# Sink attention and two MLPs on one core: q of block 1 split by ACT and DVE, sink values moved behind block 2's splits, five PSUM banks for block 0's scores, fewer matmuls of zeros

## The chip, the cores and the metric

The kernel runs on one core of a Trainium2 chip. The metric is the device time in microseconds, the median of several executions. One further execution was taken with the hardware profiler; all rows below are from it. Engines: PE is TensorE (PEld its weight loads), DVE VectorE, ACT ScalarE, POOL GpSimd; SP only issues DMAs.

## The reference

Attention over 2 batches, 8 heads, 768 positions, head size 64: each query sees the first 4 positions (the sinks) and the last 128 positions up to itself. Then two MLPs over the 1536 tokens of width 512.

```python
scores = scale * q @ k.T                      # scale = 1/8
keep = (pos_k < 4) | ((0 <= pos_q - pos_k) & (pos_q - pos_k < 128))
a = exp(where(keep, scores, -1e9) - rowmax); a = a / (a.sum() + 1e-9)
x = (a @ v) as [1536, 512]
h = x @ w_in;  P = a0 + a1 h + a2 h^2 + a3 h^3;  Q = 1 + |b0 h| + |b1| h^2
x = (P / (Q + 1e-6)) @ w_out                  # MLP 1, 2048 hidden
h = max(x @ w_in2, 0);  out = (h * h) @ w_out2
```

## The kernel before

All products are made of two-part float32: an operand is split into a rounded part "hi" and the rest "lo", and PE sums hi·hi, hi·lo and lo·hi. A split is two instructions: a cast (hi), then a subtraction (lo).

**Blocks and slots.** Attention runs over 12 blocks of 128 queries (6 in each batch), a block over 4 slots of two heads each. One loop over slots `s` (block `i`, pair `g`) is written out on PE, ACT and DVE, each with its own order within a slot:

- PE: `scores(s)` for the pair; `turn_p(s-3)` transposes the probabilities of three slots earlier; `weigh_values(s-4)` multiplies them with v; in some slots `turn_x`, `turn_sinks`, `weigh_sinks` as well. In slots 0 to 3 `keep_busy(5)` stands after the scores, five matmuls of a zero tile into bank 2; `keep_busy(18)` stands ahead of slot 0.
- DVE: `mask_scores(s)`, one instruction a head that reads PSUM, adds the mask and takes the row maximum; `normalise` for finished halves of blocks; at slot 6 the lo part of the sink values (`vs_sb`).
- ACT: `copy_turned(s-3)`, then `exp_pair(s)`; at slot 5 the hi part of the sink values.

**Block 0's operands** come in two halves each, cast by ACT (L671) and subtracted by DVE (L816). From block 1 on POOL does both steps: `split_k(i)` (L357, L359), then `split_q(i)` (L366, L368). After block 1's splits POOL makes the sink values, v of the sinks spread over a table in which each head sees only its own rows: two memsets, six selects (L379), two products (L385). From block 2 on it does `split_k(i)`, `split_q(i)` and some tiles of the MLP weights (`split_weights`: L412, L414), up to `2 * (i - 1)` tiles by block `i`, 19 in all by block 11. Tile 19, and those behind it, wait for the end of the attention.

**Order on SP.** SP issues all loads in one queue, in order: block 0's k and q in halves, k and q of block 1, v of block 0, the sink rows of v three times, v of block 1, the coefficients (L299, L300), and then for each block `i` from 2: k and q of block `i` (`load_qk`, L272, L275), v of block `i-1`, and weight tiles by the same rule as POOL. k and q have two buffers each: block `i` is loaded when POOL has split block `i-2`, block 2 when all of block 0 is split.

**PSUM.** Scores of head `h` go to bank `5 + h % 3`, so the pair of a slot waits until the first head of the slot before has been masked. Banks 0, 1 and 4 turn over among the transposes, 2 and 3 hold the outputs; from the end of the attention on 4 to 7 hold the hidden tiles.

**Waits around the change.** `scores` of a block's first pair waits for POOL's split of that block's k and q:

```python
if i > 0 and g == 0:
    pe.wait_ge(k_split, i)
    pe.wait_ge(q_split, i)
if 2 * p + 1 >= S_RING:
    pe.wait_ge(masked, 2 * p + 2 - S_RING)
```

Of the kernel before, what the change touches and what calls it, by code (L numbers as in the profile page):

```python
# [20 lines left out]
def sink_attention_two_mlps(nc: bass.Bass, n_sink, q_f, k_f, v_t, v_sink, w_in_1, w_out_1,  # L21
# [38 lines left out]
    with ctx:  # L60
# [3 lines left out]
        def sem(name):  # L64
            return ctx.enter_context(nc.semaphore(name))
# [64 lines left out]
        first_in = [sem(f"first_in{j}") for j in range(4)]  # L130
        first_cast, first_split = sem("first_cast"), sem("first_split")
        q_cast, q_split = sem("q_cast"), sem("q_split")
        k_cast, k_split = sem("k_cast"), sem("k_split")
        vs_cast, vs_split = sem("vs_cast"), sem("vs_split")
        vs_in = sem("vs_in")
# [59 lines left out]
        def fl(ap):  # L195

            return ap.bitcast(f32)
# [58 lines left out]
        def t_place(kind, k):  # L256

            return T_PLACE[kind, k]

        def s_bank(h):  # L260

            return S_BANK + h % S_RING


        @block.sync
        def _(sp):
            def load_qk(i):
                if i == LOADS:
                    sp.wait_ge(first_split, 4)
                elif i > LOADS:  # L270
                    sp.wait_ge(k_split, i - LOADS)
                sp.dma_start(k_raw[:, i % LOADS], k_f[i]).then_inc(k_in[i % LOADS], 16)  # L272
                if i > LOADS:
                    sp.wait_ge(q_split, i - LOADS)
                sp.dma_start(q_raw[:, i % LOADS], q_f[i]).then_inc(q_in[i % LOADS], 16)  # L275

            def load_v(i):
                b, t = divmod(i, NT)
                if i >= KB - 1:
                    sp.wait_ge(pv_done, PAIRS * (i - KB + 2))  # L280
                sp.dma_start(v_sb[:, i % KB, 0:HEADS, 0:D],
                             v_t[b, t * BLK:(t + 1) * BLK, :].rearrange("p (h d) -> p h d", d=D)).then_inc(v_in[i % KB], 16)

            def load_weights(m, f):
                n = w_tile(m, f)
                if n >= RAWS:
                    sp.wait_ge(w_lo, n - RAWS + 1)
                src = (w_in_1, w_out_1, w_in_2, w_out_2)[m]
                sp.dma_start(raw[:, n % RAWS], src[f, :, :]).then_inc(raw_in[n % RAWS], 16)

            for j in range(4):
                dst, src = ((k_raw, k_f), (q_raw, q_f))[j % 2]
                sp.dma_start(dst[:, 0, HALVES[j // 2]], src[0, :, HALVES[j // 2]]).then_inc(first_in[j], 16)  # L293
            load_qk(1)
            load_v(0)
            for part in range(3):
                sp.dma_start(vs_raw[part * SR:(part + 1) * SR, :, 0:D], v_sink.rearrange("b p d -> p b d")).then_inc(vs_in, 16)
            load_v(1)
            sp.dma_start(coef[:, 0:4], coef_a.partition_broadcast(128)).then_inc(coef_in, 16)  # L299
            sp.dma_start(coef[:, 4:6], coef_b.partition_broadcast(128)).then_inc(coef_in, 16)  # L300
            n = 0
            for i in range(2, NB):
                load_qk(i)
                if i > 2:
                    load_v(i - 1)
                while n < min(FT + FREE, 2 * (i - 1)):
                    load_weights(*W_ORDER[n])
                    n += 1
            load_v(NB - 1)
            for m, f in W_ORDER[n:]:  # L310
                load_weights(m, f)

            for n in range(NC * 4):
                sp.wait_ge(o_copied[n % 4], n // 4 + 1)
                sp.dma_start(out[n * 128:(n + 1) * 128, :], out_tile(n)).then_inc(stored[n % 4], 16)
            for j in range(4):
                sp.wait_ge(stored[j], 16 * NC)
# [3 lines left out]
        def _(pool):  # L321
# [39 lines left out]
            def split_q(i):  # L361
                u = i % QB
                pool.wait_ge(q_in[i % LOADS], loaded(i))
                if i >= QB:
                    pool.wait_ge(scored, PAIRS * (i - QB + 1))
                nc.gpsimd.tensor_scalar(q_hi[:, u], q_raw[:, i % LOADS], 1.0, 0.0, ALU.mult, ALU.add).then_inc(q_cast, 1)  # L366
                pool.wait_ge(q_cast, i)
                nc.gpsimd.tensor_tensor(q_lo[:, u], q_raw[:, i % LOADS], fl(q_hi[:, u]), ALU.subtract).then_inc(q_split, 1)  # L368

            split_k(1)  # L370
            split_q(1)
            nc.gpsimd.memset(vs_raw[:, :, D:VD], 1.0).then_inc(vs_ready, 1)
            nc.gpsimd.memset(own_head[:], 1.0).then_inc(vs_ready, 1)
            n = 2
            for part in range(3):
                rows = slice(part * SR, (part + 1) * SR)
                for base, sign in ((0, 1), (NS - 1, -1)):
                    pool.wait_ge(vs_ready, n)
                    nc.gpsimd.affine_select(out=own_head[rows], in_=own_head[rows], compare_op=ALU.is_ge, fill=0.0, base=base,  # L379
                                            pattern=[[-sign * NS, HEADS]], channel_multiplier=sign).then_inc(vs_ready, 1)  # L380
                    n += 1
            pool.wait_ge(vs_ready, n)
            pool.wait_ge(vs_in, 48)
            for b in range(BATCH):
                nc.gpsimd.tensor_tensor(vs_f[:, b], vs_raw[:, b, :].unsqueeze(1).broadcast_to([3 * SR, HEADS, VD]),  # L385
                                        own_head[:].unsqueeze(2).broadcast_to([3 * SR, HEADS, VD]), ALU.mult).then_inc(vs_ready, 1)
                n += 1
            assert n == VS_STEPS
            def paced(tiles):
                if tiles <= NTILE:  # L390
                    pool.wait_ge(down1, tiles)
# [25 lines left out]
            for i in range(2, NB):  # L417
                split_k(i)
                split_q(i)
                while w < min(FT + FREE, 2 * (i - 1)):  # L420
                    split_weights(*W_ORDER[w])
                    w += 1
            for m, f in W_ORDER[w:]:
# [4 lines left out]
        def _(pe):  # L428
# [4 lines left out]
            def scores(p):  # L433
                i, g = divmod(p, PAIRS)
                blocks, slots, _ = window(i)
                cols = BLK if len(slots) == 1 else SEG
                if i == 0 and g % 2 == 0:
                    pe.wait_ge(first_split, 2 + g)
                if i > 0 and g == 0:
                    pe.wait_ge(k_split, i)  # L440
                    pe.wait_ge(q_split, i)
                if 2 * p + 1 >= S_RING:
                    pe.wait_ge(masked, 2 * p + 2 - S_RING)
                for n, (qq, kk) in enumerate(((q_hi, k_hi), (q_lo, k_hi), (q_hi, k_lo))):
                    for a in range(2):
                        rows = slice(D * a, D * (a + 1))
                        bank = s_bank(2 * p + a)
                        last = nc.tensor.matmul(ps[:, bank, 0:len(slots) * cols].rearrange("p (j k) -> p j k", k=cols),  # L448
                                                qq[rows, i % QB, g, :], kk[rows, blocks, g, 0:cols], start=(n == 0), stop=(n == 2))
                last.then_inc(scored, 1)  # L450
# [9 lines left out]
            def t_bank(kind, k):  # L460
                bank, before = t_place(kind, k)
                if before:
                    t_read(*before)
                return bank

            def turn_p(p):
# [137 lines left out]

            FIRST_UPS = [PAIRS_ALL + 1, PAIRS_ALL + 2, PAIRS_ALL + 4, PAIRS_ALL + 5]
            pe.wait_ge(idle_ready, 1)
            keep_busy(18, O_BANK)
            for s in range(SLOTS):
                i, g = divmod(s, PAIRS)
                if s < PAIRS_ALL:  # L610
                    scores(s)
                if s < 4:
                    keep_busy(5, O_BANK)
                if 3 <= s < PAIRS_ALL + 3:
                    turn_p(s - 3)
                if 4 <= s < PAIRS_ALL + 4:
                    weigh_values(s - 4)
                if s in X_SLOTS:
# [24 lines left out]
        def _(act):  # L643
# [49 lines left out]
            for s in range(SLOTS):  # L693
# [2 lines left out]
                    copy_turned(s - 3)  # L696
                if s < PAIRS_ALL:
                    exp_pair(s)
                if s == PAIRS_ALL + 2:
                    head(0)  # L700
                if g == 0 and i - 1 in FAR:
# [14 lines left out]
                if g == 2 and i - 1 in FAR:  # L716
# [2 lines left out]
                    if k >= 1:  # L719
                        act.wait_ge(o_done, 2 * k)  # L720
                    nc.scalar.activation(pst_sb[:], ps[0:3 * SR, t_place("s", k)[0], 0:BLK], ACT.Copy).then_inc(pst_ready, 1)
                if s == 5:
                    act.wait_ge(vs_ready, VS_STEPS)
                    nc.scalar.activation(vs_sb[:], vs_f[:], ACT.Copy).then_inc(vs_cast, 1)
                if s == 3 * PAIRS:
# [79 lines left out]
        def _(dve):  # L805
# [84 lines left out]
            for s in range(SLOTS):  # L890
# [2 lines left out]
                    normalise(2 * (i - 2))  # L893
                if s < PAIRS_ALL:
                    mask_scores(s)
                if (g == 1 and 2 <= i <= NB) or (g == 0 and i == NB + 1):
                    normalise(2 * (i - 2) + 1)
                if g == 1 and i - 1 in FAR:
# [7 lines left out]
                if s - 1 in X_SLOTS:  # L906
# [2 lines left out]
                    tok = slice(x * BLK, (x + 1) * BLK)  # L909
                    nc.vector.tensor_tensor(x_lo[:, :, tok], ps[:, t_place("x", x)[0], :].rearrange("p (c n) -> p c n", c=KT),  # L910
                                            fl(x_hi[:, :, tok]), ALU.subtract).then_inc(xa_lo, 1)
                if s == 6:

                    dve.wait_ge(vs_cast, 1)
                    rows = slice(2 * SR, 3 * SR)
# [106 lines left out]
```

## Time and profile before

| | us |
|---|---|
| median of 3 runs | 646.59 (646.58 to 647.2) |
| the profiled execution's own time | 643.8 |
| its span, first to last instruction | 642.1 |
| PE busy | 633.6 (99%) |
| DVE, ACT, POOL busy | 386.2, 325.4, 177.0 |

The profiled execution is 2.8 us shorter than the median of the runs, and 1.7 us of it lie outside the span. A busy time of PE counts matmuls from issue to modelled end, so that neighbours overlap.

### The profile page before, as it was taken

Reading aid. Unit: us, or ns where it says so; the run is one execution under the profiler, and the core shown is the slowest. Engines: PE = TensorE matmul, PEld = TensorE weight load, DVE = VectorE, ACT = ScalarE, POOL = GpSimd, SP = SyncE. Lnnn points to the kernel's source line nnn. Section 1 sums busy time; section 2 is a strip of 40 time slices with the busy share of each in tenths; the row PEclk is TensorE's granted clock in tenths of the full one; section 3 lists DMA queues with packets and bytes.
Section 4 is the critical chain, followed back from the end, with each engine's and each line's share of the span. In section 5 each row is a group of like instructions: output and inputs, shape, how many; then the busy total and the mean of one; then the engine's idle time right before and its main releaser. Section 6 shows DMA issues by size and latency. Waiting matters only on the chain.

```text
span 642.1 us, 8757 instructions
## 1 busy us (share of the span) xinstructions
PE 633.6 (99%) x3230; PEld 527.4 (82%) x3230; DVE 386.2 (60%) x744; ACT 325.4 (51%) x592; POOL 177.0 (28%) x190
## 2 busy tenths in 40 slices
PE   9899998999999999999999999999999999999997
PEld 7788887888888888888888888888888888888886
DVE  4656654799997999887999856444332222222222
ACT  5776775688875777666777632222222222222212
POOL 8999971122300000000000468885200000000000
PEclk9999999999999999999999999999999999999999
DMA  7444533021110000000000123331010000010001
GB/s 202 130 147 140 169 112 100 4 63 50 51 33 1 0 2 1 1 1 0 2 0 2 49 69 97 98 99 50 1 65 1 1 0 1 0 67 0 2 0 66
DMA packets 27739, 30.08 MB, mean 47 GB/s; under 512 B 14640, under 2 KB 15152, under 8 KB 27696
## 3 DMA queue, kind: packets, MB, share of 16 engines
q1 hardware_dynamic: 27696, 29.52, 15.0%
q8 instruction: 26, 0.43, 0.3%
q14 instruction: 17, 0.14, 0.1%
HBM read 26.36 MB, written 3.15 MB: 46 GB/s over the span
## 4 chain that ended last, share of the span: by engine, by line
PE 95%; POOL 2%; DVE 2%; DMA 1%; issue 0%; ACT 0%; SPq 0%; POOLq 0%
PE ps L557 40%; PE ps L575 20%; PE ps L597 20%; PE ps L497 6%; PE ps L473 3%; PE ps L448 3%; PE ps L524 1%; DMA k_raw<-in_k_f_dram 1%; POOL q_lo L368 1%; POOL k_lo L359 0%; POOL vs_f L385 0%; DVE x_lo L910 0%; DVE xn L833 0%; SPq L293 0%; PE ps L516 0%
## 5 line engine op out<-in xcount | busy, mean ns | idle before, releaser
L557 PE MATMUL ps<-x_hi,wi_hi 128*128 128x512 f32 x384 | 150.1, 391 | 0.0
L557 PE MATMUL ps<-x_hi,wi_lo 128*128 128x512 f32 x384 | 150.0, 391 | 0.0
L557 PE MATMUL ps<-x_lo,wi_hi 128*128 128x512 f32 x384 | 149.4, 389 | 0.0
L953 DVE TENSOR_TENSOR g_lo<-pv,g_hi 128x512 fp32r<-128x512 f32 x48 | 36.3, 757 | 172.1 <-ACT g_hi L780 172.1
L780 ACT ACTIVATE g_hi<-pv 128x512 fp32r<-128x512 f32 x48 | 30.4, 633 | 198.3 <-PE ps L597 190.4
L575 PE MATMUL ps<-g_hi,wo 128*128 128x512 f32 x384 | 126.7, 391 | 0.0
L597 PE MATMUL ps<-wo,g_hi 128*128 128x512 f32 x384 | 126.0, 390 | 0.0
L557 PEld LDWEIGHTS ps<-x_lo,wi_hi 128*128 128x128 f32 x384 | 72.5, 189 | 15.3
L575 PEld LDWEIGHTS ps<-g_hi,wo 128*128 128x128 f32 x384 | 72.1, 188 | 15.6 <-issue 0.7
L557 PEld LDWEIGHTS ps<-x_hi,wi_lo 128*128 128x128 f32 x384 | 72.1, 188 | 15.1
L597 PEld LDWEIGHTS ps<-wo,g_hi 128*128 128x128 f32 x384 | 72.1, 188 | 15.0
L557 PEld LDWEIGHTS ps<-x_hi,wi_hi 128*128 128x128 f32 x384 | 72.1, 188 | 14.8
L575 PE MATMUL ps<-g_lo,wo 128*128 128x512 f32 x192 | 74.7, 389 | 0.0
L597 PE MATMUL ps<-wo,g_lo 128*128 128x512 f32 x192 | 74.7, 389 | 0.0
L412 POOL TENSOR_SCALAR wi_hi<-raw 128x512 fp32r<-128x512 f32 x32 | 19.9, 622 | 192.5 <-PE ps L575 185.2
L852 DVE CUSTOM_DVE_ANT_0 p_sb<-ps,mask 128x264 f32<-128x264 f32 (+1 forms) x96 | 35.4, 406 | 36.8 <-PE ps L448 36.8
L414 POOL TENSOR_TENSOR wo<-raw,wo 128x512 fp32r<-128x512 f32 x32 | 43.0, 1344 | 41.2 <-DVE g_lo L928 39.5
L738 ACT ACTIVATE g_hi<-pv 128x512 fp32r<-128x512 f32 x48 | 30.4, 633 | 46.8 <-DVE pv L887 28.2
L497 PE MATMUL ps<-v_sb,pt_sb 128*128 128x130 f32 x352 | 47.6, 276 | 0.6 <-DVE xn L833 0.5
L414 POOL TENSOR_TENSOR wi_lo<-raw,wi_hi 128x512 fp32r<-128x512 f32 x32 | 47.0, 1469 | 2.7
L949 DVE TENSOR_TENSOR pv<-qs 128x512 f32<-128x512 f32 x48 | 47.2, 982 | 0.0
L497 PEld LDWEIGHTS ps<-v_sb,pt_sb 128*128 128x128 f32 x352 | 43.1, 191 | 1.5 <-issue 1.4
(81 smaller groups left out, 889.4 us busy)
## 6 DMA issues: line engine op xcount, KB each, us to landing
raw<-in_w_in_dram SPq DMA_DIRECT2D x32, 256.0 KB, 2.9
raw<-in_w_out_dram SPq DMA_DIRECT2D x32, 256.0 KB, 2.6
v_sb<-in_v_t_dram SPq DMA_DIRECT2D x12, 256.0 KB, 3.2
out_dram<-raw SPq DMA_DIRECT2D x12, 256.0 KB, 2.3
k_raw<-in_k_f_dram SPq DMA_DIRECT2D x11, 264.0 KB, 4.3
q_raw<-in_q_f_dram SPq DMA_DIRECT2D x11, 256.0 KB, 4.4
k_raw<-in_k_f_dram SPq DMA_DIRECT2D x2, 132.0 KB, 2.5
q_raw<-in_q_f_dram SPq DMA_DIRECT2D x2, 128.0 KB, 2.3
```

The costliest lines, as they stand in the source:

```text
L412: nc.gpsimd.tensor_scalar(hi, raw[:, n % RAWS, :], 1.0, 0.0, ALU.mult, ALU.add).then_inc(w_hi, 1)
L414: nc.gpsimd.tensor_tensor(lo, raw[:, n % RAWS, :], fl(hi), ALU.subtract).then_inc(w_lo, 1)
L448: last = nc.tensor.matmul(ps[:, bank, 0:len(slots) * cols].rearrange("p (j k) -> p j k", k=cols), qq[rows, i % QB, g, :], kk[rows, blocks, ...
L497: last = nc.tensor.matmul(own_and_spare, pt_sb[:, p % 2, a, j, :], v_sb[:, slot, h:h + 2, 0:D + 1], start=(h % 4 == 0 and j == 0), stop=en ...
L557: last = nc.tensor.matmul(ps[:, bank, :], wt[:, f, w], xt[:, d, t], start=(k == 0), stop=(k == 3 * KT - 1))
L575: last = nc.tensor.matmul(ps[:, j, :], wt[:, w], gt[:, n % 2, :], start=(f == 0 and k == 0), stop=(f == FT - 1 and k == 2))
L597: last = nc.tensor.matmul(ps[:, j, :], gt[:, n % 2, g], wt, start=(f == 0 and k == 0), stop=(f == FT - 1 and k == 2))
L738: nc.scalar.activation(g_hi[:, n % 2, :], pv[:, n % 2, :], ACT.Copy).then_inc(ghi_done, 1)
L780: nc.scalar.activation(g_hi[:, n % 2, :], pv[:, n % 2, :], ACT.Copy).then_inc(ghi2_done, 1)
L852: nc.vector.tensor_tensor_reduce(out=p_sb[:, i % PB, h].rearrange("p j k -> p (j k)")[:, 0:n], in0=ps[:, s_bank(2 * p + a), 0:n], in1=mask ...
L949: nc.vector.tensor_tensor(pv[:, n % 2, :], r, r, ALU.mult).then_inc(sq2_done, 1)
L953: nc.vector.tensor_tensor(g_lo[:, n % 2, :], pv[:, n % 2, :], fl(g_hi[:, n % 2, :]), ALU.subtract).then_inc(glo2_done, 1)
```

## The change

- q of block 1 is cast by ACT (slot 0, after `exp_pair(0)`) and subtracted by DVE (slot 1, after `mask_scores(1)`); POOL no longer touches it. `q_split` counts from block 2 on.
- POOL makes the sink values after block 2's k and q instead of after block 1's. ACT casts them at slot 9 instead of 5, DVE subtracts at slot 10 instead of 6.
- Weight tiles by block `i`: `3 * (i - 2) // 2` in place of `2 * (i - 1)`, on SP and on POOL: none at block 2, 1 by block 3, 13 by block 11.
- The eight heads of block 0 use banks 5, 6, 7, 4, 1, 5, 6, 7; a slot waits for the head that had its bank before. The first transposes in banks 4 and 1 wait for the masks of those heads.
- Matmuls of zeros: 14 ahead of slot 0 (18 before), 2 after the scores of slots 0 to 2 (5 before), 4 after the first transposes in slot 3 (5 ahead of them before).

```diff
+        S_FIRST = (5, 6, 7, 4, 1, 5, 6, 7)
         def s_bank(h):
-            return S_BANK + h % S_RING
+            return S_FIRST[h] if h < HEADS else S_BANK + (h - HEADS) % S_RING
+        def s_before(h):
+            return max((j for j in range(h) if s_bank(j) == s_bank(h)), default=None)
...
# SP, load_qk
-                if i > LOADS:
-                    sp.wait_ge(q_split, i - LOADS)
+                if i == LOADS + 1:
+                    sp.wait_ge(q1_split, 1)
+                elif i > LOADS:
+                    sp.wait_ge(q_split, i - LOADS - 1)
...
# SP and POOL, weight tiles by block i
-                while n < min(FT + FREE, 2 * (i - 1)):
+                while n < min(FT + FREE, 3 * (i - 2) // 2):
...
# POOL
             split_k(1)
-            split_q(1)
-            (sink values: 2 memsets, 6 selects, 2 products)
...
             for i in range(2, NB):
                 split_k(i)
                 split_q(i)
+                if i == 2:
+                    sink_values()
...
# PE, scores
-                    pe.wait_ge(q_split, i)
-                if 2 * p + 1 >= S_RING:
-                    pe.wait_ge(masked, 2 * p + 2 - S_RING)
+                    if i == 1:
+                        pe.wait_ge(q1_split, 1)
+                    else:
+                        pe.wait_ge(q_split, i - 1)
+                if s_before(2 * p + 1) is not None:
+                    pe.wait_ge(masked, s_before(2 * p + 1) + 1)
...
# PE, t_bank
                 if before:
                     t_read(*before)
+                elif bank in S_FIRST:
+                    pe.wait_ge(masked, S_FIRST.index(bank) + 1)
...
-            keep_busy(18, O_BANK)
+            keep_busy(14, O_BANK)
...
-                if s < 4:
-                    keep_busy(5, O_BANK)
+                if s < 3:
+                    keep_busy(2, O_BANK)
                 if 3 <= s < PAIRS_ALL + 3:
                     turn_p(s - 3)
+                if s == 3:
+                    keep_busy(4, O_BANK)
...
# ACT
+                if s == 0:
+                    act.wait_ge(q_in[1], 16)
+                    nc.scalar.activation(q_hi[:, 1], q_raw[:, 1], ACT.Copy).then_inc(q1_cast, 1)
-                if s == 5:
+                if s == 9:
                     act.wait_ge(vs_ready, VS_STEPS)
...
# DVE
+                if s == 1:
+                    dve.wait_ge(q1_cast, 1)
+                    nc.vector.tensor_tensor(q_lo[:, 1], q_raw[:, 1], fl(q_hi[:, 1]), ALU.subtract).then_inc(q1_split, 1)
-                if s == 6:
+                if s == 10:
                     dve.wait_ge(vs_cast, 1)
```

## Rows read from the trace of the kernel before

**Rows 1.** The page: its first line, and the chain that ended last by engine.

```profile
span 642.1 us, 8757 instructions
...
PE 95%; POOL 2%; DVE 2%; DMA 1%; issue 0%; ACT 0%; SPq 0%; POOLq 0%
```

**Rows 2.** Waits of PE, 0 to 128 us: us in total, times, longest.

```profile
PE ps L448 <- POOL q_lo L368: 1.7, 1, 1.7
PE ps L473 <- DVE x_lo L910: 1.6, 1, 1.6
```

**Rows 3.** Chain that ended last, 0 to 50 us: start us, us, what.

```profile
6.91 1.32 POOL k_lo L359
...
8.90 1.28 POOL q_lo L368
```

**Rows 4.** Timeline of PE: start us, us, what, [idle before it and its releaser].

```profile
1.26 4.21 PE L431 MATMUL ps<-idle 128*128 128x256 f32 x18 [1.26 <-DVE idle L807]
5.40 0.47 PE L448 MATMUL ps<-k_hi,q_hi 64*128 64x128 f32 x2
...
6.23 1.18 PE L431 MATMUL ps<-idle 128*128 128x256 f32 x5
...
7.82 0.85 PE L431 MATMUL ps<-idle 128*128 128x256 f32 x5
...
11.37 0.39 PE L448 MATMUL ps<-k_hi,q_hi 64*128 64x264 f32 x2
...
16.55 0.61 PE L497 MATMUL ps<-v_sb,pt_sb 128*128 128x130 f32 x4
18.88 0.39 PE L448 MATMUL ps<-k_hi,q_hi 64*128 64x264 f32 x2 [1.71 <-POOL q_lo L368]
...
27.47 0.39 PE L448 MATMUL ps<-k_hi,q_hi 64*128 64x264 f32 x2
```

**Rows 5.** Loads of k of block 2 (L272) and q of block 1 (L275).

```profile
L272 SPq DMA_DIRECT2D k_raw<-in_k_f_dram x1: 430/430/430, 8.2 to 8.2; - x1
...
DMA to landing us min/median/max: 4.7/4.7/4.7
...
L275 SPq DMA_DIRECT2D q_raw<-in_q_f_dram x1: 432/432/432, 3.1 to 3.1; - x1
...
DMA to landing us min/median/max: 4.0/4.0/4.0
```

**Rows 6.** Stretches of 4 us; the last two columns are DMA share and GB/s.

```profile
8.00:12.00 4.00, 4.00 (x36) 3.28 (x37) 1.46 (x12) 1.91 (x6) 3.42 (x12) 1.00 0.53 85
12.00:16.00 4.00, 4.00 (x36) 3.27 (x36) 2.41 (x13) 3.81 (x10) 3.92 (x5) 1.00 0.98 377
```

**Rows 7.** Timeline of POOL.

```profile
13.94 0.63 POOL L357 TENSOR_SCALAR k_hi<-k_raw 128x528 fp32r<-128x528 f32 x1
...
16.63 2.14 POOL L368 TENSOR_TENSOR q_lo<-q_raw,q_hi 128x512 fp32r<-128x512 f32 x1
...
30.46 0.63 POOL L357 TENSOR_SCALAR k_hi<-k_raw 128x528 fp32r<-128x528 f32 x1
...
34.41 0.62 POOL L412 TENSOR_SCALAR wi_hi<-raw 128x512 fp32r<-128x512 f32 x1
...
103.89 0.62 POOL L412 TENSOR_SCALAR wo<-raw 128x512 fp32r<-128x512 f32 x1 [9.51 <-PE ps L448]
```

**Rows 8.** Timeline of DVE and ACT.

```profile
5.28 0.42 DVE L816 TENSOR_TENSOR q_lo<-q_raw,q_hi 128x256 fp32r<-128x256 f32 x1
9.20 0.29 DVE L852 CUSTOM_DVE_ANT_0 p_sb<-ps,mask 128x128 f32<-128x128 f32 x1 [0.75 <-PE ps L448]
14.87 1.07 ACT L724 ACTIVATE vs_sb<-vs_f 96x1056 fp32r<-96x1056 f32 x1
15.97 1.68 DVE L916 TENSOR_TENSOR vs_sb<-vs_f,vs_sb 32x1056 fp32r<-32x1056 f32 x1 [0.38 <-ACT vs_sb L724]
```

**Rows 9.** Chain that ended last, 120 to 130 us.

```profile
125.17 2.97 PE ps L575 x12
```

More of the change, by code:

```diff
@@ L132, in sink_attention_two_mlps @@
         q_cast, q_split = sem("q_cast"), sem("q_split")
+        q1_cast, q1_split = sem("q1_cast"), sem("q1_split")
         k_cast, k_split = sem("k_cast"), sem("k_split")
@@ L366, in split_q @@
                 nc.gpsimd.tensor_scalar(q_hi[:, u], q_raw[:, i % LOADS], 1.0, 0.0, ALU.mult, ALU.add).then_inc(q_cast, 1)
-                pool.wait_ge(q_cast, i)
+                pool.wait_ge(q_cast, i - 1)
                 nc.gpsimd.tensor_tensor(q_lo[:, u], q_raw[:, i % LOADS], fl(q_hi[:, u]), ALU.subtract).then_inc(q_split, 1)
-            split_k(1)
-            split_q(1)
-            nc.gpsimd.memset(vs_raw[:, :, D:VD], 1.0).then_inc(vs_ready, 1)
-            nc.gpsimd.memset(own_head[:], 1.0).then_inc(vs_ready, 1)
@@ L374, in _ @@
[L374 to L388, printed above, removed]
+            def sink_values():
+                nc.gpsimd.memset(vs_raw[:, :, D:VD], 1.0).then_inc(vs_ready, 1)
+                nc.gpsimd.memset(own_head[:], 1.0).then_inc(vs_ready, 1)
+                n = 2
+                for part in range(3):
+                    rows = slice(part * SR, (part + 1) * SR)
+                    for base, sign in ((0, 1), (NS - 1, -1)):
+                        pool.wait_ge(vs_ready, n)
+                        nc.gpsimd.affine_select(out=own_head[rows], in_=own_head[rows], compare_op=ALU.is_ge, fill=0.0, base=base,
+                                                pattern=[[-sign * NS, HEADS]], channel_multiplier=sign).then_inc(vs_ready, 1)
+                        n += 1
+                pool.wait_ge(vs_ready, n)
+                pool.wait_ge(vs_in, 48)
+                for b in range(BATCH):
+                    nc.gpsimd.tensor_tensor(vs_f[:, b], vs_raw[:, b, :].unsqueeze(1).broadcast_to([3 * SR, HEADS, VD]),
+                                            own_head[:].unsqueeze(2).broadcast_to([3 * SR, HEADS, VD]), ALU.mult).then_inc(vs_ready, 1)
+                    n += 1
+                assert n == VS_STEPS
@@ L419, in _ @@
                 split_q(i)
-                while w < min(FT + FREE, 2 * (i - 1)):
+                if i == 2:
+                    sink_values()
+                while w < min(FT + FREE, 3 * (i - 2) // 2):
                     split_weights(*W_ORDER[w])
```

## The prediction

> **What bounds the kernel now.** I read the page first: almost all of the chain that ended last is PE's own work, and 2% is POOL's [rows 1]. So only time in which PE waits, or does work that is not needed, can be won. The list of PE's waits over the attention has one large entry that the change touches: 1.7 us of the scores for POOL's q_lo [rows 2]. The other, 1.6 us for DVE's x_lo, is at the end of the attention, where the order stays as it is; it moves along. The chain of waits says how POOL comes to be late: block 1's k and q follow each other [rows 3], then the sink values up to 13.94, then block 2's splits to 16.63 + 2.14 = 18.77 [rows 7]. PE ended block 1 at 16.55 + 0.61 = 17.16 and began block 2 at 18.88 [rows 4]. From there to the end of the attention PE is the bound, and the MLPs behind it run at PE's pace. The change can therefore gain what it takes off 18.88, less any wait that it puts in at a later block.
>
> **What POOL saves, and what is late next.** POOL loses q of block 1 and hands the sink values back. Their price is from the end of q_lo at 8.90 + 1.28 = 10.18 [rows 3] to k_hi of block 2 at 13.94 [rows 7], 3.76 us; q of block 1 took from the end of k_lo, 6.91 + 1.32 = 8.23, to 10.18, 1.95 us. POOL is thus free for block 2 at 8.23, which is 5.7 us earlier. It can't use that: k of block 2 is issued at 8.2 and lands 4.7 us later, at 12.9 [rows 5]. The DMA engines move only 85 GB/s from 8 to 12 us and 377 after that [rows 6], so the load is held up by small transfers, and in the queue ahead of it stand the two coefficient loads of a few bytes a row. The change does not touch that queue up to this load: its wait (block 0 split, at 5.28 + 0.42 = 5.70 [rows 8]) and the issues ahead of it are the same, and the weight tiles that go away stood behind it. In the kernel before, this landing was hidden by POOL's sink values; that cover is gone and the landing becomes the next bound.
>
> From the landing on, four POOL instructions make k and q of a block: 34.41 - 30.46 = 3.95 us, undisturbed [rows 7]. With 0.1 us to start at either end (18.77 to 18.88 is one), block 2 begins at 12.9 + 0.1 + 3.95 + 0.1 = 17.05, against 18.88: **1.83 us** gained. From below, an earlier landing gains no more than PE allows (next part); from above, a landing at 13.9 or later leaves at most 0.8.
>
> **Is PE there by then?** Slot 4 (block 1) needs k of block 1 (8.23), its q, and the mask of head 6. q lands at 3.1 + 4.0 = 7.1 [rows 5]. ACT's cast is bounded by the cast of the sink values, 1.07 us for 1056 columns [rows 8]; half of that, 0.55, for 512. DVE's subtraction is twice the 0.42 of 256 columns, 0.85 [rows 8]. So q is ready at 8.5, or, if POOL's k_lo keeps DVE out until 8.23, at 9.1. Queued behind it on DVE are the masks of slots 2 and 3; three of 0.29 give head 6 at 10.0, and slot 4 starts near 10.05 in place of 11.37 [rows 4]. ACT's queue behind the cast holds `exp_pair(1)`, whose result PE needs in slot 4 only. Block 1 then takes 17.16 - 11.37 = 5.79 us of PE, and PE is ready at 15.85, 1.2 us ahead of 17.05. So the fewer matmuls of zeros (8 shorter in slots 0 to 2 and 4 at the start, 0.17 to 0.23 us each from 0.85 / 5 and 4.21 / 18 [rows 4]), the five banks and the q split gain nothing by themselves; without them PE would arrive at 17.16 and the sum would lose 0.1. The two bank waits in the first transposes are for masks that `turn_p` needs anyway: nothing.
>
> **Block 3.** The sink values now stand behind block 2's splits: POOL ends them at 16.95 + 3.76 = 20.7 and k and q of block 3 at 24.65, with no weight tile between. PE comes to block 3 at 17.05 + (27.47 - 18.88) = 25.64 [rows 4]. The slack is 0.9 us after the 0.1 to start. What can eat it is DVE's subtraction of the sink values, now at slot 10, just then. In the kernel before it fell on POOL's q_lo, which took 2.14 instead of 1.28 us while DVE's took 1.68 [rows 7, 8]: 0.86 us for POOL. The price is thus 0.86 by that row, nothing if the two miss each other, and 1.68 if POOL stands still for all of it. PE's stall at block 3 is then 0, 0 and 0.8 us. I take 0.1, as the order of the two may come out a little worse than the one time that is seen.
>
> The Trainium skill's page "SBUF — State Buffer", section "SBUF: two separate sides", says that a VectorE instruction with two SBUF inputs and a GpSimd instruction that reads SBUF exclude each other for the whole instruction. By that rule POOL's q_lo would have been held from 16.63 to the end of DVE's at 15.97 + 1.68 = 17.65, 1.0 us, where the row shows 0.86; the stall at block 3 would be 0.1 by the rule and none by the row.
>
> **Other moved work.** ACT's cast of the sink values at slot 9 waits for POOL at 20.7; slot 9 begins 2 us after 17.05 and its exp ends after 21, so the wait is hidden by `exp_pair(9)`; if not, `copy_turned(7)` is queued behind it and PE asks for that a slot later. The weight tiles: 13 by block 11, so six tiles of about 2 us (half of the 3.95, same sizes) come after block 11's splits. SP issues their loads behind v of block 11, near the end of block 10. POOL stood idle for 9.51 us up to 103.89 [rows 7]; six tiles fill that and run to about 110, while the first down projection, which needs the 17th tile, starts at 125.17 [rows 9]: hidden by 15 us and more. The later tiles wait for the MLP's own progress. From block 4 to 11 POOL has one or two tiles a block in place of two, and is further ahead of PE than before.
>
> **Sum.** 18.88 to 17.05 gains 1.83, block 3 takes back 0.1: 1.7 us. Against the profiled execution: span 642.1 to 640.4, own time 643.8 to 642.1. The median of the runs is 2.8 us above the profiled time; I carry the difference over: 646.59 - 1.7 = **644.9**. 0.2% is 1.3 us, about what a measurement can tell from no change.
>
> **Rivals.**
>
> *The loads come sooner than in the profile* (chance 0.12). If k of block 2 lands at 11.8 or earlier, PE's 15.85 sets block 2, and POOL's chain for block 3 moves along: 18.88 - 15.85 = 3.0 us, 643.6. For it: the slow stretch from 8 to 12 us is latency of small transfers, which may differ from run to run. Against: nothing ahead of the load changes.
>
> *The stall moves to block 3* (0.20). POOL loses more than 0.9 us to DVE there, or the load lands half a microsecond later: 0.8 to 1.2 us gained, near 645.6, mostly not to be told from no change. For it: the two chains meet within 0.1 us in my sum. Against: the only row of such a clash costs 0.86.
>
> *PE's clock rises later: the other side* (0.07). The 18 matmuls of zeros took 0.23 us each, which is the lower level, 1.2 GHz, for 256 columns; the five at 6.23 took 1.18, the five at 7.82 0.85 [rows 4], so PE was at 2.4 GHz by then, after having been busy without a break since 1.26; the granted clock of the stretches from 8 us on is 1.00 [rows 6]. With fewer matmuls of zeros PE has breaks before and in slots 0 to 3. Work at the lower level takes twice as long: if the rise comes x later, PE loses about x/2. The first 1.2 us are covered, so from x = 2.4 on block 2 is late; the whole gain is gone at x = 6, and 1.3 us are lost at x = 8.7, a rise near 15.7, all through blocks 0 and 1: 647.9. Against: PE is still busy most of this time. The Trainium skill's page "TensorE: Matmul & The Clock Gate", Part 1, speaks against this edit: low is the default and sustained activity releases it.
>
> **How the numbers follow.** The forecast (gain 1.0 to 2.3, 644.3 to 645.6) has 0.61; nine tenths of it lie over 1.3 us. Faster: 0.55 + 0.12 = 0.67. Within 0.2%: 0.06 of the forecast, the 0.20, and 0.03 of the clock's case, 0.28 rounded. Slower: 0.05. The range leaves out the far ends of the first and third rival: 643.5 to 646.2.
>
> **What would show it.** Right: POOL idle from about 8.2 until k of block 2 lands near 12.9, and k_hi right behind; PE's wait ahead of block 2 still released by POOL's q_lo, at 17.0 to 17.1, PE idle for a microsecond or more before it; block 3 at 25.6 to 25.9; from there the same spacing to the end. Wrong: k landing at another time; PE arriving after POOL; a wait at block 3 of more than 0.3 us; small matmuls of slots 1 to 4 at the slow pace; a new wait for weights near the first projections.

## The result, and the profile after

The changed kernel takes 642.87 us (median of 10 runs, 641.51 to 643.54) against 646.27 (10 runs, 643.46 to 647.20): ratio 0.995, 95% interval 0.9934 to 0.9966. That is 3.4 us faster, twice the 1.7 that was forecast, and 0.6 us below the lower end of the range. Yet the profiled execution of the changed kernel is hardly shorter than the one of before:

```profile
span 641.8 us, 8731 instructions
...
PE 97%; DVE 2%; ACT 0%; issue 0%
```

These are the page's first line and its chain by engine; 642.1 us before [rows 1]. POOL has left the chain: block 2 no longer waits for it. The timeline of PE in the changed kernel, to be laid beside [rows 4]:

```profile
1.25 3.36 PE L443 MATMUL ps<-idle 128*128 128x256 f32 x14 [1.25 <-DVE idle L829]
4.54 0.47 PE L463 MATMUL ps<-k_hi,q_hi 64*128 64x128 f32 x2
...
8.48 0.79 PE L443 MATMUL ps<-idle 128*128 128x256 f32 x2
...
11.51 0.59 PE L463 MATMUL ps<-k_hi,q_hi 64*128 64x264 f32 x2
...
15.48 0.39 PE L463 MATMUL ps<-k_hi,q_hi 64*128 64x264 f32 x2
...
17.90 0.61 PE L514 MATMUL ps<-v_sb,pt_sb 128*128 128x130 f32 x4
18.45 0.39 PE L463 MATMUL ps<-k_hi,q_hi 64*128 64x264 f32 x2
...
27.04 0.39 PE L463 MATMUL ps<-k_hi,q_hi 64*128 64x264 f32 x2
```

PE reaches block 2 at 18.45 without any wait, only 0.4 us sooner than before, though it begins scores at 4.54 instead of 5.40. The reason is its pace: two matmuls of zeros take 0.79 us as late as 8.48, and a scores pair of block 1 0.59 us at 11.51 but 0.39 at 15.48. In this execution PE is at 1.2 GHz through block 0 and into block 1, which was the third rival. POOL's timeline, meanwhile, is as forecast:

```profile
7.63 1.31 POOL L368 TENSOR_TENSOR k_lo<-k_raw,k_hi 128x528 fp32r<-128x528 f32 x1
13.04 0.63 POOL L366 TENSOR_SCALAR k_hi<-k_raw 128x528 fp32r<-128x528 f32 x1 [4.09 <-DMA k_raw<-in_k_f_dram]
...
15.73 1.28 POOL L377 TENSOR_TENSOR q_lo<-q_raw,q_hi 128x512 fp32r<-128x512 f32 x1
```

And DVE's timeline, with its part of the split of q of block 1:

```profile
8.18 1.31 DVE L920 TENSOR_TENSOR q_lo<-q_raw,q_hi 128x512 fp32r<-128x512 f32 x1 [0.63 <-ACT q_hi L720]
```

POOL stands idle for 4.09 us until k of block 2 has landed, and ends q of block 2 at 15.73 + 1.28 = 17.01 (forecast 16.95). So the trace shows the forecast steps and, at the same time, nearly no gain, while the runs gain 3.4 us. The theory formed from this: executions of either kernel differ in PE's clock, and the traces on record are not typical, the one of before being shorter than most. Its rival: typical runs of before have later loads or a wait that the trace does not show.

### The profile page after: what moved, and what is told of

It is laid out like the page before. It is cut to its first block, busy times and chain, and to the rows that moved or that the text cites. A ratio compares the mean times of both kernels' runs of the same rounds, so it can differ in the third digit from the quotient of the medians.

```text
span 641.8 us, 8731 instructions
## 1 busy us (share of the span) xinstructions
PE 635.0 (99%) x3216; PEld 528.1 (82%) x3216; DVE 387.9 (60%) x745; ACT 326.0 (51%) x593; POOL 175.9 (27%) x188
## 4 chain that ended last, share of the span: by engine, by line
PE 97%; DVE 2%; ACT 0%; issue 0%
PE ps L574 40%; PE ps L592 20%; PE ps L614 20%; PE ps L514 6%; PE ps L463 4%; PE ps L490 4%; PE ps L443 1%; PE ps L541 1%; DVE x_lo L935 0%; DVE xn L855 0%; PE ps L533 0%; DVE p_sb L874 0%; PE ps L523 0%; DVE den L851 0%; DVE qs L884 0%
```

## The experiments

Each was run beside the kernel before, and the ratio is to the runs of before in the same job. "Clock" is the granted share of PE's clock over a run, which every run lists, profiled or not. It doesn't show a late rise: the runs of the changed kernel near 643.4, that of the trace above among them, list 1.0.

**e1, the kernel before once more.** No edit.

> The kernel before, once more, for its trace. Its ten runs lie from 643.46 to 647.20 us, and the one trace of it is of 643.8. Clock theory: executions differ in the moment at which PE's clock rises; a run near 646.3 shows the slow pace of the small matmuls up to 12 us or later (6.96 in the first trace), PE arriving at block 2 after 19 us with POOL's splits done before it, and the rest of the span as before. Loads theory: the clock rises near 7 us in every run, and a run near 646.3 shows k of block 1 or 2 landing 2 to 3 us later, or another wait that the first trace does not have.

Measured: 645.96 us (643.26 to 647.13), ratio 1.0003 (0.9989 to 1.0017). The trace is of a run of 646.4. Stretches of 4 us (length, then busy time of PE, PEld, DVE, ACT and POOL, the granted clock, DMA share, GB/s):

```profile
16.00:20.00 4.00, 1.12 (x10) 0.95 (x11) 3.42 (x8) 2.46 (x6) 3.92 (x4) 1.00 0.39 103
20.00:24.00 4.00, 4.00 (x24) 3.44 (x24) 0.80 (x4) 1.40 (x3) 3.83 (x5) 0.57 0.69 227
24.00:28.00 4.00, 4.00 (x38) 3.53 (x34) 2.26 (x11) 2.60 (x6) 3.83 (x5) 1.00 0.02 4
```

PE's timeline in the same trace, around slot 8, the first of block 2:

```profile
19.90 0.39 PE L448 MATMUL ps<-k_hi,q_hi 64*128 64x264 f32 x2 [2.88 <-POOL q_lo L368]
...
20.56 1.11 PE L473 MATMUL ps<-ident,p_sb 128*128 128x128 f32 x4
...
23.34 0.54 PE L448 MATMUL ps<-k_hi,q_hi 64*128 64x264 f32 x2
```

Both theories had half of it, and the clock theory the wrong end. The clock rises early (the small matmuls of slots 1 to 7 run at the fast pace), but after the wait ahead of block 2 it *falls*: 0.57 granted from 20 to 24 us. Slot 8 lasts 23.34 - 19.90 = 3.44 us instead of the 2.04 of other slots, so the fall costs 1.4 there. To the end of the span it costs 1.6: from block 2 on this trace takes 644.7 - 19.90 = 624.8 us, that of before 642.1 - 18.88 = 623.2 [rows 1, 4]. And the wait is 2.88 us, not 1.7: POOL's k_hi of block 1 begins at 7.09 (after a wait for the load) instead of 6.19, 0.9 us later, and the chain of [rows 3] moves with it. Each run's clock tells how common a fall of the clock is; where it falls only a trace shows, and e5 puts it to the test. All executions of the kernel before with a listed clock, from three sessions:

| granted clock of the run | executions | us | median |
|---|---|---|---|
| 1.0 | 13 | 643.26 to 644.58 | 643.61 |
| 0.997 or 0.995 | 61 | 644.74 to 647.46 | 645.97 |

The two groups don't overlap. The trace on which the prediction rests, of 643.8 us, is of the smaller one.

**e2, the kernel before with the new zeros alone.**

```diff
-            keep_busy(18, O_BANK)
+            keep_busy(14, O_BANK)
-                if s < 4: keep_busy(5, O_BANK)
+                if s < 3: keep_busy(2, O_BANK)
...
+                if s == 3: keep_busy(4, O_BANK)     # after turn_p
```

> The kernel before with the changed kernel's matmuls of zeros (14; 2 in slots 0 to 2; 4 in slot 3) and nothing else. Clock theory: PE works at half pace through blocks 0 and 1 in most runs, 14 matmuls of zeros fewer are worth up to 14 x 0.213 = 3.0 us there, but POOL's q_lo of block 2 at 18.8 stops PE: the median falls from 646.3 to about 644, and the fastest runs stay at 643.5. Loads theory: fewer zeros are worth nothing, 646.3. If the missing zeros keep the clock low for longer, the median rises above 646.3.

Measured: 644.75 us (644.14 to 645.67), ratio 0.9989 (0.9979 to 0.9998): 1.2 us faster by the medians. The longest runs of before don't occur here, and neither do the shortest. Stretches of the trace, then PE's timeline at block 2:

```profile
4.00:8.00 4.00, 3.46 (x29) 2.50 (x28) 2.78 (x15) 2.28 (x7) 2.60 (x11) 0.96 0.89 222
8.00:12.00 4.00, 3.51 (x20) 2.89 (x20) 0.64 (x7) 1.54 (x5) 3.57 (x10) 0.50 0.43 89
12.00:16.00 4.00, 4.00 (x26) 3.27 (x26) 1.66 (x9) 2.36 (x7) 3.76 (x6) 0.69 0.92 354
```

```profile
19.50 0.40 PE L448 MATMUL ps<-k_hi,q_hi 64*128 64x264 f32 x2 [1.28 <-POOL q_lo L368]
```

The clock rose, fell again after PE had been busy for 3.46 of the 4 us, and rose a second time. PE then arrives late at block 2, waits only 1.28 us, and there is no fall there. The slow stretch costs nothing, as POOL sets block 2 in any case.

**e3, the changed kernel with the old zeros** (the same edit, backwards).

> The changed kernel with the old matmuls of zeros (18, then 5 in each of slots 0 to 3). Clock theory: if most runs have the late rise whatever PE does, the 14 more cost up to 3.0 us in these, median near 645.5 and the fastest near 641.7; if it is the zeros that bring the rise forward, the rise comes near 7 us in the trace and all runs lie near 641.6, under the changed kernel's 642.87. Loads theory: as the changed kernel, 642.9, in all respects.

Measured: 642.11 us, all five runs from 641.72 to 642.46; ratio 0.9949 (0.9932 to 0.9965). The trace has the early rise (a scores pair takes 0.33 us from 6.71 on) and the runs near 643.4 don't occur, which fits the zeros keeping the rise early. Five runs don't show it: e9 has no such run either, with the fewer zeros.

**e4, the changed kernel with the coefficient loads behind k and q of block 2.**

```diff
-            sp.dma_start(coef[:, 0:4], ...); sp.dma_start(coef[:, 4:6], ...)
...
                 load_qk(i)
+                if i == 2:
+                    sp.dma_start(coef[:, 0:4], ...); sp.dma_start(coef[:, 4:6], ...)
```

> The changed kernel with the two coefficient loads issued behind k and q of block 2 instead of ahead. k of block 2 lands 2 us or more earlier than the 12.9 seen so far, as the small transfers no longer stand ahead of it. Prediction's theory (the landing is the bound of block 2): up to 1.4 us faster in runs with an early clock (641.6 to about 640.3), where PE arrives at 15.6 and POOL would be done at 15. Clock theory: the runs with a late rise (near 643.4) don't move, as PE arrives at 18.4 after POOL in either case.

Measured: 642.25 us, in two groups: 640.92, 641.20, 641.39 and 643.10, 643.24, 643.33. POOL's timeline at the split of k of block 2:

```profile
10.29 0.63 POOL L367 TENSOR_SCALAR k_hi<-k_raw 128x528 fp32r<-128x528 f32 x1 [1.95 <-DMA k_raw<-in_k_f_dram]
```

It begins at 10.29 instead of 13.04, 2.7 us sooner. SP's timeline says where that comes from. First the changed kernel's first trace (L308, L309 are the coefficients, L279 is k of block 2), then e4's:

```profile
6.52 1.05 SPq L308 DMA_DIRECT2D coef<-in_moe_a_dram  x1
7.62 0.43 SPq L309 DMA_DIRECT2D coef<-in_moe_b_dram  x1
8.10 0.43 SPq L279 DMA_DIRECT2D k_raw<-in_k_f_dram  x1
```

```profile
6.59 0.65 SPq L279 DMA_DIRECT2D k_raw<-in_k_f_dram  x1
```

Issuing the two small loads takes SP 1.5 us, so k of block 2 is issued at 6.59 instead of 8.10; and it lands 3.6 us after its issue instead of 4.9. The lower group is some 0.4 us below the lower runs of the changed kernel (641.51 to 641.73), less than the 1.4 that was allowed for; no trace of it was taken. The upper group stays where it was, since PE comes late there in any case: the trace is of its run of 643.33, two zeros take 0.79 us in it at 8.48, and block 2 begins at 18.25, against 18.45 in the first trace after.

**e5, the kernel before with zeros in the wait.**

```diff
+                if s == 7:
+                    keep_busy(14, 4)
```

> The kernel before with 14 matmuls of zeros at the end of slot 7 (into bank 4, free there), where PE waits for block 2's q. They take about 1.65 us, less than the wait of 1.7 to 2.9 us, so PE gets to block 2 no sooner. Theory of the fall (PE's idle wait ahead of block 2 lets the clock fall to 1.2 GHz for a stretch in most runs): the granted clock is 1.00 throughout in all runs, and the runs lie at 643.3 to 644.9 with a median near 644.3, against 645.95. If the fall comes from something else (the small matmuls of blocks 0 and 1, or a fixed time after the start), it stays near 20 us and the median is 646.

Measured: 644.23 us, 643.46 to 645.05, ratio 0.9984 (0.9972 to 0.9996); all 12 runs have a clock of 0.999 or 1.0, where 18 of the 23 runs of before beside them have less. The trace is of a run of 645.05; one of its stretches of 4 us:

```profile
20.00:24.00 4.00, 3.96 (x36) 3.59 (x36) 1.97 (x11) 2.07 (x5) 3.83 (x5) 1.00 0.72 241
```

And PE's timeline, with the added zeros in its first row:

```profile
16.90 1.91 PE L431 MATMUL ps<-idle 128*128 128x256 f32 x14
20.04 0.39 PE L448 MATMUL ps<-k_hi,q_hi 64*128 64x264 f32 x2 [1.23 <-POOL q_lo L368]
...
22.08 0.39 PE L448 MATMUL ps<-k_hi,q_hi 64*128 64x264 f32 x2
```

Block 2 begins at 20.04, even later than in e1, yet slot 8 takes 2.04 us and the clock stays at 1.00. Added work made the kernel 1.2 us faster by the medians of that job (645.45 to 644.23); this trace and that of e1 differ by 644.7 - 643.3 = 1.4 us. From block 2 on e5 takes 643.3 - 20.04 = 623.3 us, as the trace of before without a fall. So in these runs it is the idle wait that makes the clock fall, and the fall is a cost beside the wait.

**e6, the changed kernel with the old zeros and the coefficient loads later** (e3 and e4 together).

> The changed kernel with the old matmuls of zeros and the coefficient loads behind k and q of block 2. Clock theory: the old zeros keep the early rise, so all runs have a clock of 1.00 and lie within 1 us of each other; PE comes to block 2 at 16.5 and POOL is done at 14.3, so the late landings lose their hold: 641.6 to 642.0, at most 0.4 us better than the old zeros alone (642.11). Prediction's theory that the landing is the bound of block 2: the same, and more (1 us or so) if k of block 2 lands late in most runs.

Measured: 641.43 us (640.95 to 641.96, six runs, clock 1.0), ratio 0.9937 (0.9919 to 0.9955), a little below what was expected. Block 2 begins at 15.99 with no wait for POOL:

```profile
15.99 0.39 PE L464 MATMUL ps<-k_hi,q_hi 64*128 64x264 f32 x2
```

**e7, the kernel before with the q split alone** (ACT's and DVE's part as in the change; POOL's `split_q(1)` left out).

> The kernel before with q of block 1 split by ACT and DVE and nothing else. Landing theory: POOL makes the sink values from 8.2 to 12.0 and still waits for k of block 2 at 12.9; block 2 begins at 17.1, or 17.9 where DVE's sink subtraction holds POOL's q_lo; PE's wait is under 1 us and the clock doesn't fall: median 642.3 to 643.2, nearly all of the gain of the change. If each part of the change is needed: 645 or so.

Measured: 643.69 us (642.65 to 645.66), ratio 0.9972 (0.996 to 0.9984), less than expected. POOL was done at 16.5, but another wait took over. DVE's timeline:

```profile
16.06 1.57 DVE L927 TENSOR_TENSOR vs_sb<-vs_f,vs_sb 32x1056 fp32r<-32x1056 f32 x1 [0.39 <-ACT vs_sb L732]
17.66 0.43 DVE L860 CUSTOM_DVE_ANT_0 p_sb<-ps,mask 128x264 f32<-128x264 f32 x1
```

PE's timeline in the same trace, at the first scores of block 2:

```profile
18.25 0.39 PE L453 MATMUL ps<-k_hi,q_hi 64*128 64x264 f32 x2 [1.00 <-DVE nmax L860]
```

The mask of slot 7 queues behind DVE's sink subtraction, and the scores of slot 8 need its bank. In the kernel before this lay hidden under POOL's lateness; moving the sink values removes it.

**e8, the kernel before with the sink values moved and the weight tiles later, alone.**

> The kernel before with the sink values behind block 2's splits (ACT's and DVE's parts at slots 9 and 10) and the later weight tiles, nothing else. Landing theory: POOL is free at 10.2 and waits for k of block 2 until 12.9; block 2 at 17.05, where PE arrives at about 17.1; no wait, no fall of the clock: median 642.2 to 642.8. If the stall moves to block 3, 0.3 to 0.8 us more, seen as a wait of the scores there.

Measured: 642.30 us (642.00 to 642.67, six runs), ratio 0.9949 (0.9932 to 0.9965). As expected: POOL ends block 2's q at 16.72 and PE begins block 2 at 17.22 with no wait.

```profile
15.44 1.28 POOL L368 TENSOR_TENSOR q_lo<-q_raw,q_hi 128x512 fp32r<-128x512 f32 x1
```

```profile
17.22 0.39 PE L451 MATMUL ps<-k_hi,q_hi 64*128 64x264 f32 x2
```

This part by itself has the whole gain of the change, within what can be told apart. The moved sink values and the later weight tiles were not run apart from each other.

**e9, the changed kernel once more.** No edit.

> The changed kernel once more. Clock theory: its runs fall into two groups, near 641.6 (early rise: PE waits for POOL at block 2, which starts near 17) and near 643.4 (late rise, at 13 to 15 us: PE comes to block 2 after 18); the trace shows one of the two and says which by the pace of slots 1 to 4. If the two groups are not of the clock's rise, a run near 643.4 shows the fast pace in slots 1 to 4 and some other wait.

Measured: 641.80 us (641.59 to 642.23, six runs), ratio 0.994 (0.9924 to 0.9956). The two groups that were expected don't occur: no run is near 643.4. The trace is the one that the prediction described. PE's timeline:

```profile
4.46 0.33 PE L463 MATMUL ps<-k_hi,q_hi 64*128 64x128 f32 x2
...
9.42 0.39 PE L463 MATMUL ps<-k_hi,q_hi 64*128 64x264 f32 x2 [0.83 <-DVE nmax L874]
...
16.51 0.39 PE L463 MATMUL ps<-k_hi,q_hi 64*128 64x264 f32 x2 [1.28 <-issue]
...
25.12 0.39 PE L463 MATMUL ps<-k_hi,q_hi 64*128 64x264 f32 x2
```

POOL's timeline:

```profile
12.45 0.63 POOL L366 TENSOR_SCALAR k_hi<-k_raw 128x528 fp32r<-128x528 f32 x1 [4.76 <-DMA k_raw<-in_k_f_dram]
15.14 1.27 POOL L377 TENSOR_TENSOR q_lo<-q_raw,q_hi 128x512 fp32r<-128x512 f32 x1
...
22.85 2.16 POOL L377 TENSOR_TENSOR q_lo<-q_raw,q_hi 128x512 fp32r<-128x512 f32 x1
```

The scores pair takes 0.33 us from slot 0 on, so the clock is up at 4.46; PE stands before block 2 and starts 0.10 us after POOL's q_lo ends at 16.41 (the releaser is not resolved and reads "issue"). DVE's subtraction of q of block 1, in the same trace:

```profile
7.95 0.69 DVE L920 TENSOR_TENSOR q_lo<-q_raw,q_hi 128x512 fp32r<-128x512 f32 x1 [1.44 <-ACT q_hi L720]
```

**e10, the changed kernel without zeros in slots 0 to 3** (the 14 at the start stay).

> The changed kernel without any matmul of zeros in slots 0 to 3 (14 ahead of slot 0 stay). Clock theory: PE is idle between the scores and the clock rises late in nearly every run, 14 us or later; but 10 matmuls of 0.213 us are gone, so at the low level PE may come to block 2 as early as with them: 642.5 to 644, and no run at 641.6 with an early rise. Work theory (zeros are just work that PE has to do): up to 1.2 to 2.1 us faster than the changed kernel wherever PE is the bound, 641.6 in all runs.

Measured: 643.62 us (642.62 to 644.78, 12 runs), 1.8 above e9. Stretches of the trace:

```profile
4.00:8.00 4.00, 2.69 (x29) 2.04 (x28) 2.68 (x12) 2.67 (x7) 3.05 (x11) 0.99 0.88 250
8.00:12.00 4.00, 2.45 (x14) 2.01 (x14) 2.41 (x13) 2.38 (x9) 0.23 (x1) 0.50 0.59 135
12.00:16.00 4.00, 4.00 (x27) 3.27 (x26) 1.55 (x8) 2.00 (x7) 3.23 (x4) 0.66 0.46 175
```

And PE's timeline around the fall:

```profile
7.09 0.44 PE L490 MATMUL ps<-ident,p_sb 128*128 128x128 f32 x2
9.55 0.59 PE L463 MATMUL ps<-k_hi,q_hi 64*128 64x264 f32 x2 [2.02 <-DVE nmax L870]
```

The time is as expected, the way to it is not: no late rise, as the scores run at the fast pace from 4.55 on. PE is then busy for 2.7 of the 4 us up to 8 and idle from 7.53 to 9.55; the clock falls near 8 us and is back only after 14. Block 2 begins at 17.55 instead of e9's 16.51. Less work, and slower: the zeros are not just work that PE has to do. Not all of the 1.8 us is the clock's: by the spans of the runs the medians differ by 1.5 us (641.55 against 640.05), and in the trace 0.5 of that comes after block 3 has begun, most of it a wait of 0.34 for DVE's xn. The rest lies outside the span and is not explained.

**e11, e8 with the coefficient loads later.**

> The kernel before with the sink values behind block 2's splits, the later weight tiles and the coefficient loads behind k and q of block 2; q of block 1 on POOL, three banks and the old zeros as before. Tells whether the q split and the five banks are worth anything once landing and clock are out of the way. PE comes to block 2 near 17.1 as with the sink move alone, POOL is done near 15: no gain over that (642.3), 641.9 to 642.4. If the landing was still the bound there, up to 0.5 us faster.

Measured: 641.67 us (641.30 to 642.32, six runs), ratio 0.9938 (0.9922 to 0.9954), a little under what was expected. Without the q split, the five banks and fewer zeros it is as fast as the changed kernel of e9.

**e12, the changed kernel with 14 zeros at the start, 5 in each of slots 0 to 3, and the coefficient loads later** (e6 with the first count changed).

> The changed kernel with 14 matmuls of zeros ahead of slot 0, the old 5 in each of slots 0 to 3, and the coefficient loads behind k and q of block 2. Against 18 and 5 (641.43): four zeros of 0.213 us less ahead of the first scores, which can start at 4.5 instead of 5.0 to 5.4. Clock theory: dense enough for the early rise in all runs; 0.4 to 0.8 us faster, near 640.8. If the four were needed for the rise: two groups again, with runs above 642.5.

Measured: 641.22 us, ratio 0.9937 (0.9915 to 0.9958): five runs from 640.58 to 641.39 and one of 644.51, which no trace explains. It is the lowest median, not told apart from e6 and e11. The medians of all three are below that of the changed kernel's first ten runs; against e9 those of e12, e6 and e11 are lower by 0.6, 0.4 and 0.1 us.

## Why the prediction was wrong

**The step that failed** is the one from the trace to the median: "The median of the runs is 2.8 us above the profiled time; I carry the difference over". The difference was not a constant outside the change's reach. It had two parts, both at the place that the change works on. First, in 61 of 74 executions of before PE's clock fell; in the one of them that was traced, e1, it fell behind the idle wait ahead of block 2 and cost 1.6 us, and e5 shows the cause: with that wait filled, none of 12 runs has the low clock. Second, in e1 k of block 1 reached POOL 0.9 us later than in the trace of before, and everything of POOL up to 18.77 hung on it [rows 3, 7]; how common that is, no list of the runs shows. Without the wait neither matters: the changed kernel takes block 2's start from the landing of k of block 2, and its trace of e9, of a run of 641.65, lies 0.15 us below the median of its job, not 2.8. The account closes on the traces e1 and e9: block 2 starts 19.90 - 16.51 = 3.4 us earlier and the fall is gone, 1.6; from block 2 on e9 takes 639.9 - 16.51 = 623.4 us, 0.2 more than before; the sum is 4.8, and the spans are 644.7 and 639.9. By medians it is less: 3.8 us in e9's job (645.58 to 641.80), as not every run of before has the fall, and 3.4 in the first, where five of the ten runs of the changed kernel are near 643.4.

**What was right.** Between the two traces in which the clock rises early and does not fall, 642.1 to 639.9, the change is worth 2.2 us; forecast 1.7. Some of the excess is luck: k of block 2 is being split at 12.45 in e9, where 13.0 was forecast.
- From block 2 on "the same spacing to the end": 623.2 us before, 641.8 - 18.45 = 623.4 and 623.4 in the two traces after.
- Block 2 starts with the landing of k of block 2 plus POOL's four instructions: forecast 12.9 and 17.05; 13.04 and 17.01 for POOL in the first trace, 12.45 and 16.51 in e9. e4 shows what delays that load.
- The stall at block 3, forecast 0.1: from block 2 to block 3 it takes 25.12 - 16.51 = 8.61 us against 8.59 [rows 4], nothing. The clash is there, q_lo of POOL takes 2.16 instead of 1.27 us, and the slack just covers it, as the row of before had it [rows 7]: q_lo ends at 25.01 in e9, and PE begins at 25.12.
- Slot 4 by 10.05: 9.42 in e9. The subtraction of q on DVE was set at 0.85. It takes 0.69 in e9, where POOL's k_lo is done before it starts, and 1.31 in the first trace after, where it starts at 8.18 and POOL's k_lo runs until 8.94. This is the exclusion that the Trainium skill's "SBUF — State Buffer", section "SBUF: two separate sides", states. It stays under cover.
- The fewer matmuls of zeros, the five banks and the q split "gain nothing by themselves": e8 has the gain without them. For the zeros this holds beside the other parts only. Alone, on the kernel before, fewer of them gain 1.2 us by the medians (e2), by a way that the prediction didn't have: PE comes later to POOL's q, and the short wait is not followed by a fall. In the changed kernel, taking the rest out of slots 0 to 3 loses (e10). That the q split alone would do was not said in the prediction; e7 shows that it would not.

**The rival of the clock** was thought of at the wrong kernel. Its mechanism is real: the first trace after and that of e4 show it, where PE comes to block 2 at 18.45 and 18.25; the other runs near 643.4, about 1.8 us above the rest, are put with them by their time. By the prediction's terms (the first 1.2 us covered, half of the rest lost) a rise near 13.95 instead of 7 would cost 3.5 - 1.2 = 2.3 us; it cost 18.45 - 17.05 = 1.4. But it was weighed only against the changed kernel, at 0.07, and only as a late rise. A fall at a wait was never asked of the kernel before, whose wait of 1.7 us and unexplained 2.8 us of median stood in plain sight. The Trainium skill's "TensorE: Matmul & The Clock Gate", section "Why this matters for your kernels", warns of idle gaps between matmuls; here the fall came after a wait of 2.88 us in e1, and not after the one of 1.71 [rows 4]; in e10 it came within one of 2.02, behind 4 us in which PE had been busy for 2.7.

**Open.** Why the late rise took about half of the first ten runs and of e4's six, but none of e9's six, is not known; each kernel's traces alone don't tell what differs at the start. The record has e4 on another chip than e9, so chance and chip can't be told apart. Nor is it known why k of block 1 lands when it does (POOL takes it up at 6.19 and at 7.09 in the two traces of before). e12's run of 644.51 isn't explained either.

## What to carry to other kernels

When the profiled execution is shorter than nearly all plain runs, something differs between them at places that may be the very ones of the change, and the difference is not a constant to be added: list the clock of every run, and profile the kernel again until a trace of a typical run is at hand, before a sum is made on it. An idle wait of TensorE after which its clock falls costs more than its length, so removing it gains more than the row of the wait says, and merely filling it gains the fall (e5). Matmuls of zeros are not only work to be cut: while another engine sets the pace they cost nothing, and without them the clock may fall (e10). So measure the cut of zeros apart from the rest of a change.

## What the hardware showed that was not expected

- 14 matmuls of zeros added to a wait made the kernel 1.2 us faster by the medians (e5), and 10 removed from slots with little other work made the changed kernel 1.8 us slower (e10 against e9), 1.5 of it within the span.
- The granted clock in the profile reads 1.00 in stretches ahead of the first rise where the matmuls run at half pace: in the first trace after, two zeros take 0.79 us at 8.48, against 0.50 in e9, and the stretch from 8 to 12 us reads 1.00. After a fall it reads 0.50, with the same pace (e2, e10). Until the first rise the pace has to be read from the matmuls.
- Two loads of 2 KB and 1 KB, a few bytes a row, delayed the 264 KB load behind them by 2.7 us (e4: 10.29 against 13.04): 1.5 us because SP was busy issuing them, the rest between its issue and its landing.
